# Forming h in the expert runs with twenty one-tile products, in five lines of products with a bank each, in place of twenty-two

## The diff under test

The 24 tile products of a run's h (2 by 4 by 3 tiles) are formed by 20 products in place of 22. The 20 products have 14 sums of the 8 tiles of w1 as one factor (beside four plain tiles), and 16 sums of the 12 tiles of x (one of them a negation), beside plain ones, as the other. They are added up in five banks, called lines a to e. Lines b, c, d and e begin with a state that VectorE or ScalarE writes into the bank (a difference of what other lines held), and matmuls then add to it. In the first run line d begins without it, and three more matmuls mark banks e, b and c as begun. Each run after the first has ten VectorE operations of 128 x 512 beside gates and group sums, where there were five, and three copies by ScalarE where there was one. The groups with w2 have three banks in place of four during the expert runs. The factors of x are summed and split during attention and behind it, on GpSimd for the first 256 of 512 columns and on VectorE for the others. The sums of weights have buffers of their own, and w2 is loaded straight into the place of its low part.

The core of the diff:

```diff
+    NX = 20
+    XB0, XB1, XC0, XC1, X12, X13, X15, X18, X9, X4, X10, X16, X6, X2, X14, X1, X7, X19, X17, X20 = range(NX)
+    NW = 18
+    W01, W10, W13, W02, V0, V1, V2, V3, WD, WE, WA, WB, WG, WAB, WB02, WA13, WR0, WS11 = range(NW)
+    LEVEL = WAB
+
+    TERMS = {
+        "a1": ((WA13, X18),), "a2": ((WE, X13),), "a3": ((WG, X19),), "a4": ((W13, X20),), "a5": ((WA, X16),),
+        "a": ((V0, X1), (V1, X2)),
+        "b1": ((W02, X17),), "b": ((V0, XB0), (W01, X4)),
+        "e1": ((WB, X10),), "e": ((WR0, XC0),),
+        "c1": ((WAB, X14),), "c2": ((WS11, XC1),), "c": ((V2, X6), (V3, X7)),
+        "d1": ((WB02, X15),), "d2": ((WD, X12),), "d": ((V2, XB1), (W10, X9)),
+    }
+    FIRST_LINES = ("a1", "d1", "a2", "d2", "d", "a3", "a4", "b1", "a5", "e1", "c1", "a", "b", "c2", "e", "c")
+    LINES = ("a1", "a2", "a3", "a4", "b1", "a5", "e1", "c1", "d1", "a", "c2", "d2", "b", "c", "e", "d")
...
+        a1_kept, a2_kept, a3_kept = v1, u2, u3
+        d_first, d_more, d_whole, d_begin = hl_s[:, 2, :], hh_s[:, 3, :], hl_s[:, 3, :], hh_s[:, 2, :]
...
+        line_a, line_b, line_c, line_d, line_e = ps[2], ps[0], ps[1], ps[3], ps[4]
 
         def group_bank(g):
-            return ps[4 + g % GB]
+            return ps[5 + g % 3] if g < GR * NQ else ps[4 + g % 4]
+
+        def bank_freed(g):
+
+            if g < GR * NQ:
+                return max(0, g - 2)
+            return max(GR * NQ, g - 3)
...
+
+            half = HALF[0]
+            right, mid, left = part_of(2, half), part_of(1, half), part_of(0, half)
+            pool.wait_ge(att_left, 10)
+            pool.wait_ge(route_out, 16)
+            tt(xf_s[:, X6:X2 + 1, half], acc[:, 1:4:2, right], acc[:, 1:4:2, mid], ALU.add).then_inc(right_sum[0], 1)
+            pool.wait_ge(right_sum[0], 1)
+            tt(xf_s[:, X14, half], acc[:, 0, right], xf_s[:, X6, half], ALU.add).then_inc(right_sum[0], 1)
+            pool.wait_ge(right_sum[0], 2)
+            tt(xf_s[:, X7, half], xf_s[:, X14, half], acc[:, 2, right], ALU.subtract).then_inc(right_sum[0], 1)
+            tt(xf_s[:, X20, half], xf_s[:, X2, half], acc[:, 3, left], ALU.add).then_inc(right_part, 1)
+            pool.wait_ge(right_sum[0], 3)
+            tt(xf_s[:, X19, half], xf_s[:, X2, half], xf_s[:, X7, half], ALU.subtract).then_inc(right_sum[0], 1)
+            pool.wait_ge(right_sum[0], 4)
+            pool.wait_ge(right_part, 1)
+            tt(xf_s[:, X20, half], xf_s[:, X7, half], xf_s[:, X20, half], ALU.subtract).then_inc(right_sum[0], 1)
+            tt(xf_s[:, X17, half], acc[:, 2, left], xf_s[:, X19, half], ALU.subtract).then_inc(right_sum[0], 1)
+            pool.wait_ge(both_y[0], 1)
+            tt(xf_s[:, X16, half], xf_s[:, X14, half], xf_s[:, X16, half], ALU.subtract).then_inc(right_sum[0], 1)
+            pool.wait_ge(left_neg, 1)
+            tt(xf_s[:, X10, half], xf_s[:, X10, half], xf_s[:, X14, half], ALU.subtract).then_inc(right_sum[0], 1)
+            tt(xf_s[:, X2, half], xf_s[:, X14, half], xf_s[:, X2, half], ALU.subtract).then_inc(right_sum[0], 1)
...
+            right_low(1, X1, acc[:, 0, 2 * CW:3 * CW])
+            pool.wait_ge(mid_hi, 2)
+            low(xf_l[:, XC0, :], acc[:, 0, CW:2 * CW], xf_h[:, XC0, :]).then_inc(mid_lo, 1)
+            low(xf_l[:, XC1, :], xf_s[:, XC1, :], xf_h[:, XC1, :]).then_inc(mid_lo, 1)
+            pool.wait_ge(right_sum[0], 9)
+            pool.wait_ge(right_sum[1], 9)
+            right_low(8, X2, xf_s[:, X2, :])
+            right_low(9, X6, xf_s[:, X6, :])
+            right_low(10, X7, xf_s[:, X7, :])
...
+                    r, f, n = up_tiles(j), wf_s[j % 2], sums_to(j - 1)
+                    tt(f[:, WA:WB + 1, :], r[:, 1:5:3, :], r[:, 3:7:3, :], ALU.add).then_inc(ws_sum, 1)
+                    tt(f[:, WD:WE + 1, :], r[:, 2:4, :], r[:, 6:8, :], ALU.add).then_inc(ws_sum, 1)
+                    tt(f[:, WG, :], r[:, 2, :], r[:, 7, :], ALU.add).then_inc(ws_sum, 1)
+                    pool.wait_ge(ws_sum, n + 1)
+                    tt(f[:, WB02, :], f[:, WB, :], r[:, 2, :], ALU.add).then_inc(ws_sum, 1)
+                    tt(f[:, WA13, :], f[:, WA, :], r[:, 7, :], ALU.add).then_inc(ws_sum, 1)
+                    tt(f[:, WAB, :], f[:, WA, :], f[:, WB, :], ALU.add).then_inc(ws_sum, 1)
+                    tt(f[:, V0:V1 + 1, :], r[:, 0:4:2, :], r[:, 1:4:2, :], ALU.subtract).then_inc(ws_sum, 1)
+                    tt(f[:, V2:V3 + 1, :], r[:, 5:8:2, :], r[:, 4:8:2, :], ALU.subtract).then_inc(ws_sum, 1)
+                    pool.wait_ge(ws_sum, n + 5)
+                    tt(f[:, WR0:WS11 + 1, :], f[:, WB02:WA13 + 1, :], r[:, 0:6:5, :], ALU.add).then_inc(ws_sum, 1)
+                    return
...
+            a1_keep(0)
+            act.wait_ge(att_left, NCH)
+            copy(xf_h[:, X1, :], acc[:, 0, 2 * CW:3 * CW]).then_inc(right_hi, 1)
+            d_keep(d_first, "d1")
+            a2_keep(0)
+            d_keep(d_more, "d2")
+            right_high(X19, 4)
+            right_high(X20, 5)
+            right_high(X17, 6)
+            right_high(X14, 2)
+            d_keep(d_whole, "d")
+            right_high(X16, 7)
+            right_high(X10, 8)
+            right_high(X2, 9)
+            right_high(X6, 1)
+            begin_b(0)
+            right_high(X7, 3)
+            d_high(0)
+            for k in range(OUTS - 2):
+                hidden_high(k)
+            for w in range(1, NQ):
+                a1_keep(w)
+                hidden_high(OUTS * w - 2)
+                hidden_high(OUTS * w - 1)
+                a2_keep(w)
+                a_high(w + 1)
+                begin_b(w)
+                s_high(w + 1)
                 d_high(w)
-                for k in range(2, OUTS):
+                for k in range(OUTS - 2):
                     hidden_high(OUTS * w + k)
+            hidden_high(OUTS * NQ - 2)
+            hidden_high(OUTS * NQ - 1)
...
+            dve.wait_ge(right_sum[0], 9)
+            dve.wait_ge(right_sum[1], 9)
+
+            def right_low(n, which):
+
+                dve.wait_ge(right_hi, n)
+                sub(xf_l[:, which, :], xf_s[:, which, :], xf_h[:, which, :]).then_inc(right_lo, 1)
+
+            right_low(2, X19)
+            right_low(3, X20)
+            right_low(4, X17)
...
+            def a3_keep(w):
+                dve.wait_ge(piece_done, made(w, "a3"))
+                dve.wait_ge(a1_out, w + 1)
+                if w > 0:
+                    dve.wait_ge(e_sum, w)
+                tt(a3_kept[:, :], line_a, a1_kept[:, :], ALU.subtract).then_inc(a3_out, 1)
+
+            def begin_e(w):
+
+                dve.wait_ge(b_begun, w + 1)
+                dve.wait_ge(a3_out, w + 1)
+                if w > 0:
+                    dve.wait_ge(r_ready, OUTS * w)
+                tt(line_e, line_a, a3_kept[:, :], ALU.subtract).then_inc(e_begun, 1)
+
+            def begin_d(w, dst):
+                dve.wait_ge(piece_done, made(w, "b1"))
+                dve.wait_ge(a2_out, w + 1)
+                if w == 1:
+                    dve.wait_ge(d_out, 3)
+                elif w > 1:
+                    dve.wait_ge(r_ready, OUTS * w - 2)
+                tt(dst, a2_kept[:, :], line_b, ALU.subtract).then_inc(d_begun, 1)
+
+            def begin_c(w):
+                dve.wait_ge(piece_done, made(w, "a5"))
+                if w > 0:
+                    dve.wait_ge(r_ready, OUTS * w - 3)
+                tt(line_c, a3_kept[:, :], line_a, ALU.subtract).then_inc(c_begun, 1)
+
+            def z_keep(w):
+                dve.wait_ge(piece_done, made(w, "e1"))
+                tt(a1_kept[:, :], a1_kept[:, :], line_e, ALU.subtract).then_inc(z_out, 1)
+
+            def c1_keep(w):
+                dve.wait_ge(piece_done, made(w, "c1"))
+                dve.wait_ge(c_begun, w + 1)
+                tt(a3_kept[:, :], line_c, a2_kept[:, :], ALU.subtract).then_inc(c1_out, 1)
+
+            def d1_keep(w):
+                dve.wait_ge(piece_done, made(w, "d1"))
+                dve.wait_ge(c1_out, w + 1)
+                tt(a3_kept[:, :], line_d, a3_kept[:, :], ALU.add).then_inc(d1_out, 1)
+
+            def c2_keep(w):
+                dve.wait_ge(piece_done, made(w, "c2"))
+                dve.wait_ge(z_out, w + 1)
+                tt(a1_kept[:, :], a1_kept[:, :], line_c, ALU.subtract).then_inc(c2_out, 1)
+
+            def u_sum(w):
+
+                dve.wait_ge(piece_done, made(w, "d2"))
+                dve.wait_ge(c2_out, w + 1)
+                dve.wait_ge(r_ready, OUTS * w + 2)
+                tt(line_b, a1_kept[:, :], line_d, ALU.subtract).then_inc(d2_out, 1)
+
+            def sum_e(w):
+                dve.wait_ge(piece_done, made(w, "e"))
+                dve.wait_ge(d1_out, w + 1)
+                tt(line_e, line_e, a3_kept[:, :], ALU.add).then_inc(e_sum, 1)
...
+            a3_keep(0)
+            right_low(5, X14)
+            right_low(6, X16)
+            begin_e(0)
+            right_low(7, X10)
+            begin_d(0, d_begin)
+            begin_c(0)
+            z_keep(0)
+            c1_keep(0)
```

(237 more changed lines are left out.)

675 lines of the change are left out of this document (395 added, 280 removed).

## The program it belongs to

```python
x = attention(q, k, v, lam)              # decayed linear attention, 2 x 768 tokens, 8 heads of 64
# x: (1536, 512)
p = domain_probs / domain_probs.sum(-1)  # (1536, 4)
out = 0
for e in range(4):
    h = np.maximum(x @ w1[e], 0.0)       # w1[e]: (512, 1024)
    out += p[:, e:e+1] * (h @ w2[e])     # w2[e]: (1024, 512)
a, b = out @ v1, out @ v2                # (512, 1024) each
return (a * b @ w3) @ w_out              # all float32
```

## The kernel as it stood

| | before |
|---|---|
| median of three runs | 787.13 us |
| the profiled execution's own time | 788.1 us |
| its span | 786.3 us |
| PE busy | 776.8 us (99%), 3934 matmuls |
| DVE busy | 434.4 us (55%) |
| POOL busy | 430.7 us (55%) |
| ACT busy | 208.0 us (26%) |
| PE in the chain that ended last | 94% |
| granted TensorE clock | 9 tenths or more in all 40 slices |

### Its profile

How to read it: one execution, slowest core, us unless ns; L and a number is a source line. 1 busy time by engine, 2 the same in 40 slices (tenths; PEclk the granted TensorE clock), 3 DMA queues, 4 the chain that set the end, 5 groups by cost and what they waited for, 6 DMA issues and landing times.

```text
span 786.3 us, 10140 instructions
## 1 busy us (share of the span) xinstructions
PE 776.8 (99%) x3934; PEld 642.1 (82%) x3934; DVE 434.4 (55%) x639; ACT 208.0 (26%) x292; POOL 430.7 (55%) x381
## 2 busy tenths in 40 slices
PE   9999999999999999999999999999998999999998
PEld 7888888888888888888888888888886788888887
DVE  6547874554554545445535445455479544636356
ACT  7432331221122212212222222122234222223110
POOL 8825485656557546565665475656667443342400
PEclk9999999999999999999999999999999999999999
DMA  9987211011110010310100111101000200100004
GB/s 328 329 291 235 79 57 54 0 54 55 41 53 28 28 54 1 93 55 0 54 28 27 54 41 55 53 1 53 29 26 3 78 23 5 54 27 1 0 1 161
DMA packets 26591, 51.31 MB, mean 65 GB/s; under 512 B 3112, under 2 KB 9008, under 8 KB 26544
## 3 DMA queue, kind: packets, MB, share of 16 engines
q1 hardware_dynamic: 26384, 50.64, 19.2%
q10 hardware_dynamic: 160, 0.02, 0.0%
HBM read 45.38 MB, written 5.28 MB: 64 GB/s over the span
## 4 chain that ended last, share of the span: by engine, by line
PE 94%; DVE 4%; issue 1%; POOL 1%; ACT 0%; ACTq 0%; DVEq 0%
PE banks L1303 41%; PE banks L1276 28%; PE banks L1286 15%; PE banks L1187 5%; PE banks L1199 1%; PE banks L1233 1%; PE banks L1223 1%; PE banks L1241 1%; DVE xs_l L804 0%; PE banks L1249 0%; DVE probs L862 0%; DVE qs L872 0%; PE banks L1164 0%; DVE acc L1005 0%; POOL w_l L516 0%
## 5 line engine op out<-in xcount | busy, mean ns | idle before, releaser
L1005 DVE TENSOR_TENSOR acc<-banks,acc 128x512 f32<-128x512 f32 x215 | 147.1, 690 | 148.3 <-PE banks L1303 135.5
L516 POOL TENSOR_TENSOR hl<-ring,hh 128x512 fp32r<-128x512 f32 x96 | 138.0, 1451 | 161.2 <-ACT hh L623 161.2
L623 ACT ACTIVATE hh<-ring 128x512 fp32r<-128x512 f32 x120 | 75.8, 632 | 404.1 <-DVE ring L981 345.3
L516 POOL TENSOR_TENSOR w_l<-up_raw,w_h 128x1024 fp32r<-128x1024 f32 x43 | 103.5, 2406 | 91.7 <-ACT w_h L623 91.7
L1303 PE MATMUL banks<-hh,d_h 128*128 128x512 f32 x384 | 149.4, 389 | 0.0
L1303 PE MATMUL banks<-hl,d_h 128*128 128x512 f32 x384 | 149.4, 389 | 0.0
L1303 PE MATMUL banks<-hh,d_l 128*128 128x512 f32 x384 | 149.4, 389 | 0.0
L1276 PE MATMUL banks<-xs_h,w_h 128*128 128x512 f32 x336 | 131.2, 391 | 3.9 <-DVE u L962 3.2
L1276 PE MATMUL banks<-xs_l,w_h 128*128 128x512 f32 x336 | 130.8, 389 | 0.0
L1276 PE MATMUL banks<-xs_h,w_l 128*128 128x512 f32 x336 | 130.8, 389 | 0.0
L1303 PEld LDWEIGHTS banks<-hh,d_l 128*128 128x128 f32 x384 | 72.1, 188 | 15.0
(11 more groups left out here) (133 smaller groups left out, 973.3 us busy)
## 6 DMA issues: line engine op xcount, KB each, us to landing
dn_raw<-in_moe_w SPq DMA_DIRECT2D x16, 512.0 KB, 3.3
up_raw<-in_moe_w SPq DMA_DIRECT2D x14, 512.0 KB, 3.3
w_raw<-in_w3T SPq DMA_DIRECT2D x16, 256.0 KB, 7.4
up_raw<-in_w SPq DMA_DIRECT2D x8, 512.0 KB, 3.3
pb<-route_scratch SPq DMA_DIRECT2D x12, 256.0 KB, 3.5
out<-acc SPq DMA_DIRECT2D x11, 256.0 KB, 2.1
wo_raw<-in_w_out SPq DMA_DIRECT2D x8, 256.0 KB, 6.9
chunk_w<-in_kT SPq DMA_DIRECT2D x8, 256.0 KB, 4.6
```

The lines of the kernel that those rows point to most:

```text
L516: return tt(dst, whole, high.bitcast(F32), ALU.subtract)
L623: return nc.scalar.activation(dst, src, ACT.Copy)
L1005: tt(cols, group_bank(g), cols, ALU.add).then_inc(acc_done, 1)
```

## Expected

TensorE was taken to set the time in the expert runs, other engines hiding the new work. 787.1 - 21.5 + 7 + 1.5 + 0.5 + about 1 for small waits = 775.6, said as 775 us, range 769 to 781.

## Timing with the edit

The kernel now needs 0.72% more time.

The changed kernel takes 793.11 us (median of four runs, 792.52 to 793.57) against 787.26 us before: a ratio of 1.0072 with a 95% interval of 1.0056 to 1.0088. It is slower by 0.7%, where 775 us was forecast. The profiled execution spans 791.8 us, 5.5 us more than before.

A forecast was written before the change was run, and what follows sets the result against it.

The forecast's parts named there:

- The saving: In the 16 expert runs: 6 of 138 matmuls fewer in each, 96 in all, or 21.5 us.
- The strongest rival that it named: Expert runs: VectorE's or GpSimd's chain misses its place by 1.5 us, 15 runs lose 22 us, about 797 us; slower 0.06.
- the price at the start: From attention's end into run 1: about 7 us of waits, about 1.5 us at run 1's first groups, 0.5 us marking matmuls.
- about 7 us: Run 0's waits: 1 us until its first product, 2 to 3 us before line a's third, 4 us along later products.
- 1.5 us at the first groups: Run 1's first groups wait for line c's h, the last piece made: about 1.5 us more than before.
- 0.5 us for three marking matmuls: At the start: the three marking matmuls take 0.5 us.

## Review

### Why the prediction was wrong

**The saving was right.** The forecast took 6 matmuls of 0.224 us from each of 16 runs, 21.5 us, and expected the ten VectorE operations and three copies of each run to hide behind TensorE in runs 1 to 15. From the first group with w2 to the end the span shrank by 19.5 us, with 84 matmuls fewer at 0.227 us (19.1 us); the other twelve fall into the stretch before it. In the middle of the expert runs TensorE was busy for 50.00 of 50 us, with VectorE at 30.33 and GpSimd at 32.36 us. The strongest rival that it named, a chain missing its place in every run, did not occur.

**The step that failed is the price at the start.** The forecast put it at 9 us: "about 7 us" of waits, of which 1 us until the first product of run 0 (the first expert run), 1.5 us at the first groups and 0.5 us for three marking matmuls. It measured 25 us: 10.0 us until the first product, and 15.0 us, where 8 us were forecast, from there to the first group. Two terms were wrong.

First, attention was given 1 us of delay. It ended 10.0 us later (92.80 to 102.81 us). VectorE has about 0.8 us to spare in a chunk of 3.6 us; the changed kernel gives it two new sums and a negation after one chunk, ahead of the state update for which TensorE waits, and GpSimd an instruction of 3.45 us in the same chunk. VectorE's scaling of q, 0.68 us in most chunks, then took 2.93 us, and TensorE waited 3.44 us, and 4.00 us two chunks later. With GpSimd's instructions of that length cut in six each, attention's last product came 5.5 us earlier and 3.6 us came off the time (789.50 us). With the sums spread over the chunks it came 6.8 us earlier, while the scaling stayed at 2.95 us. So both the order of the sums and the standstill beside GpSimd are shown. With both mended, and the tables of powers loaded first, 8.6 of the 10.0 us went; but the time fell by 3.9 us only (789.26 us), since run 0 grew longer. The forecast looked at VectorE's load in the expert runs and not at its timeline in attention.

Second, run 0 was priced by single waits, 6 us in it and 1.5 us more at the first groups. From its first product to the first group it took 33.0 us in place of 18.1 us. There are no groups between its dependent pieces, as the forecast said; the waits in it are for sums, copies and low parts that VectorE and ScalarE make behind the last chunk. With TensorE kept busy and at full clock this part hardly shrank: from the first product to the second product of run 1 it took 30.6 us in place of 32.2 us, where its 66 matmuls need 15.0 us. So some 15.6 us of waiting stood where the forecast had 6 to 7.5 us. And the sums that the change splits between two engines gained nothing by it: nine half-width sums beside GpSimd took 8.2 us, nine full-width sums on VectorE 7.5 us.

The Trainium skill, "SBUF — State Buffer", section "Who interferes with whom", says that a VectorE instruction with two inputs in SBUF contends with a GpSimd instruction that reads SBUF, and that the later one stands still until the first has ended. The trace agrees: 2.93 us in place of 0.68 us beside a GpSimd instruction of 3.45 us, 1.65 in place of 0.69 us beside ones of 1.3 to 1.7 us, while VectorE's operations that read a bank kept 0.69 us (one of them, at 119.44 us in the changed kernel, in the middle of a GpSimd instruction of 2.83 us).

**The clock was left out.** In the waits the granted clock fell, to a mean of 0.72 between 100 and 135 us, and some 30 of the matmuls of that stretch took a step of 0.427 us (1.2 GHz) in place of 0.227 us. The forecast had no term for it. With filling matmuls in the waits the clock stayed at 1.00 and the time fell by 3.1 us by the medians, to 790.04 us. So the clock is the smaller part of the loss, since what TensorE gained it mostly waited for.

**The main cause of the outcome** is the making of the new x factors on VectorE and GpSimd at the seam between attention and the runs: 25 us were added there (10 and 15, some 3 us of them by the clock and 0.8 us by the late tables of powers) and 19.5 us were saved behind it. The strongest single sign: two kernels with the same sums, of which one holds GpSimd still while VectorE makes six sums and three low parts, differ by 3.3 us (784.32 and 787.59 us). With the same 20 products, the seam put in another order (short GpSimd instructions, one sum to a chunk, the tables of powers loaded first, the right-hand sums on VectorE alone with GpSimd still, first low parts early) and 16 filling matmuls, the kernel took 782.47 us, 0.9947 (0.9933 to 0.9960) of before. Of the 10.6 us that came off, 9.1 us lie ahead of run 0. Run 0 itself still took 30.4 us up to the first group, against 33.0 us in the changed kernel and 18.1 us before. That its chain of dependent products is the reason is read from TensorE's waits and from what the full clock left; no run took a link out of that chain. What a 775 us kernel would need, a run 0 that hides behind other work, wasn't tried.

### What to carry to other kernels

A cut of matmuls in a loop is paid for where its operands are first made: read the timelines of the helper engines at the seam, chunk by chunk, and not their share of the span. New work on a helper engine goes behind what the busy engine waits for, in pieces no longer than the slack of one step. Two engines that take turns at the same memory are one engine, as VectorE and GpSimd here: the sums split between them gained nothing, and a long instruction of one was a wait of the other. An earlier start is worth what the next piece lets through: attention that ended 8.6 us earlier gave 3.9 us, and a product that started 2.2 us earlier gave nothing.

### What the runs showed of the hardware

- VectorE's operations with both inputs in SBUF stand still while a GpSimd operation on SBUF runs: 128x512 took 2.93 us beside a GpSimd instruction of 3.45 us, 0.89 us when that was cut into instructions of 128x256. Three of them in alternation with GpSimd's took 5.08 us, 1.90 us alone. Operations that read one input from a bank kept 0.69 us. An operation with one input in SBUF, a negation of 128x512, wasn't free of it: 0.94 us beside GpSimd, 0.41 us alone.
- In short instructions GpSimd took longer for the same work beside VectorE: six low parts of 128x256 took 5.68 us, one of 128x1536 took 3.45 us. How much of this is VectorE's turns in between and how much the instructions' own cost isn't shown.
- The granted clock fell where TensorE waited 3.44 us and then 4.00 us (0.82 from 92 to 112 us), and it stayed at 1.00 where 14 and 16 matmuls that nothing reads were put in front of these waits. Run 0, with waits of 0.7 to 2.8 us, was at 1.2 GHz for some 30 matmuls, some of them right behind a single wait of 2.75 us (steps of 0.43 us from 129.75 us on, of 0.227 us ahead of the wait); with fillers for none.
